# First pair's loads, masks and identity ahead of a branch, and its limits read by one load

## What was changed

A new class `Early` holds the first pair's buffers and the masks at fixed addresses. Their loads, the masks and the identity are issued ahead of the branch; the fast branch takes them over, and the general one waits for the loads and takes over the identity. The four limit words come as one input of 1x2 64-bit numbers and are read by one call. The masks are made in another order, with the identity last. The general branch, which is not executed with these inputs, is changed to match and not shown.

```diff
-        q_sb = [sb(f"q_sb{s}", [P, S]) for s in range(2)]
-        k_sb = [sb(f"k_sb{s}", [P, KS]) for s in range(2)]
-        v_sb = [sb(f"v_sb{s}", [P, T, P]) for s in range(2)]
+        q_sb = [early.q_sb, sb("q_sb1", [P, S])]
+        k_sb = [early.k_sb, sb("k_sb1", [P, KS])]
+        v_sb = [early.v_sb, sb("v_sb1", [P, T, P])]
 
         v_sink = [sb(f"v_sink{s}", [P, T - 2, P]) for s in range(2)]
         v_split = [sb(f"v_split{s}", [P, T - 2, P], F32R) for s in range(2)]
         w_raw = x_nat[2:6]
-        mask = sb("mask", [P, W])
-        mask1 = sb("mask1", [P, W])
-        mask0 = sb("mask0", [P, P])
+        mask, mask1, mask0 = early.mask, early.mask1, early.mask0
...
-                wait_count(sp, scores, SCORES * (n - 1))
-                sp.dma_start(q_sb[s][:], qT[bass.ds(n, 1)].rearrange("o p s -> (o p) s")).then_inc(q_in[s], 16)
-                sp.dma_start(k_sb[s][:], kT[bass.ds(n, 1)].rearrange("o p s -> (o p) s")).then_inc(k_in[s], 16)
-
-                wait_count(sp, sunk, 2 * n - 2)
-                sp.dma_start(v_sb[s][:], vP[bass.ds(n, 1)].rearrange("o p t d -> (o p) t d")).then_inc(v_in[s], 16)
+                if not (isinstance(n, int) and n == 0):
+                    wait_count(sp, scores, SCORES * (n - 1))
+                    sp.dma_start(q_sb[s][:], qT[bass.ds(n, 1)].rearrange("o p s -> (o p) s")).then_inc(q_in[s], 16)
+                    sp.dma_start(k_sb[s][:], kT[bass.ds(n, 1)].rearrange("o p s -> (o p) s")).then_inc(k_in[s], 16)
+
+                    wait_count(sp, sunk, 2 * n - 2)
+                    sp.dma_start(v_sb[s][:], vP[bass.ds(n, 1)].rearrange("o p t d -> (o p) t d")
+                                 ).then_inc(v_in[s], 16)
                 if isinstance(n, int) and n == 0:
                     sp.wait_ge(zeroed, 2)
...
             for s in range(2):
                 nc.gpsimd.memset(v_sink[s][:], 0.0).then_inc(zeroed, 1)
-            for m in (mask, mask1, mask0, ident, *(x.bitcast(F32) for x in sink_probs)):
-                nc.gpsimd.memset(m[:], 0.0).then_inc(zeroed, 1)
-            pool.wait_ge(zeroed, 8)
-
-            nc.gpsimd.affine_select(out=ident[:], in_=ident[:], compare_op=ALU.not_equal, fill=1.0, base=0,
-                                    pattern=[[-1, P]], channel_multiplier=1).then_inc(consts, 1)
-            for m, prev, own in ((mask, 0, OWN), (mask1, 0, OWN), (mask0, None, 0)):
-                if prev is not None:
-
-                    nc.gpsimd.affine_select(out=m[:, prev:prev + P], in_=m[:, prev:prev + P], compare_op=ALU.is_gt,
-                                            fill=-BIG / SCALE, base=0, pattern=[[1, P]],
-                                            channel_multiplier=-1).then_inc(consts, 1)
-
-                nc.gpsimd.affine_select(out=m[:, own:own + P], in_=m[:, own:own + P], compare_op=ALU.is_ge,
-                                        fill=-BIG / SCALE, base=0, pattern=[[-1, P]],
-                                        channel_multiplier=1).then_inc(consts, 1)
-            pool.wait_ge(consts, 6)
-
-            nc.gpsimd.memset(mask1[:, 0:NS], 0.0).then_inc(consts, 1)
-            nc.gpsimd.memset(mask1[:, P:OWN], -BIG / SCALE).then_inc(consts, 1)
-            nc.gpsimd.memset(mask0[:, 0:NS], 0.0).then_inc(consts, 1)
+            for x in sink_probs:
+                nc.gpsimd.memset(x.bitcast(F32)[:], 0.0).then_inc(zeroed, 1)
+            pool.wait_ge(zeroed, 4)
...
-            dve.wait_ge(consts, 9)
+            dve.wait_ge(masks_done, 3)
...
-            pe.wait_ge(consts, 1)
+            pe.wait_ge(ident_done, 2)
...
+class Early:
+
+
+
+    def __init__(self, nc, ctx):
+        self.q_sb = place(nc, "q_sb0", [P, S], F32, FIXED)
+        self.k_sb = place(nc, "k_sb0", [P, KS], F32, FIXED + 4 * S)
+        self.v_sb = place(nc, "v_sb0", [P, T, P], F32, FIXED + 4 * (S + KS))
+        at = FIXED + 4 * (2 * S + KS)
+        self.mask0 = place(nc, "mask0", [P, P], F32, at)
+        self.mask1 = place(nc, "mask1", [P, KEYS], F32, at + 512)
+        self.mask = place(nc, "mask", [P, KEYS], F32, at + 512 + 1056)
+        self.q_in, self.k_in, self.v_in, self.zeroed, self.masks_step, self.masks_done, self.ident_done = (
+            ctx.enter_context(nc.semaphore(n))
+            for n in ("q_in0", "k_in0", "v_in0", "early_zeroed", "masks_step", "masks_done", "ident_done"))
+
+    def sync(self, sp, qT, kT, vP):
+        sp.dma_start(self.q_sb[:], qT[0]).then_inc(self.q_in, 16)
+        sp.dma_start(self.k_sb[:], kT[0]).then_inc(self.k_in, 16)
+        sp.dma_start(self.v_sb[:], vP[0]).then_inc(self.v_in, 16)
+
+    def gpsimd(self, pool, ident):
+        low = -BIG * float(D) ** 0.5
+        own = P + FAST_SINK
+        for m in (self.mask0, self.mask1, self.mask):
+            pool.memset(m[:], 0.0).then_inc(self.zeroed, 1)
+        pool.memset(ident[:], 0.0).then_inc(self.ident_done, 1)
+        pool.wait_ge(self.zeroed, 3)
+
+        pool.affine_select(out=self.mask0[:], in_=self.mask0[:], compare_op=ALU.is_ge, fill=low, base=0,
+                           pattern=[[-1, P]], channel_multiplier=1).then_inc(self.masks_step, 1)
+        for m in (self.mask1, self.mask):
+            pool.affine_select(out=m[:, 0:P], in_=m[:, 0:P], compare_op=ALU.is_gt, fill=low, base=0,
+                               pattern=[[1, P]], channel_multiplier=-1).then_inc(self.masks_step, 1)
+            pool.affine_select(out=m[:, own:own + P], in_=m[:, own:own + P], compare_op=ALU.is_ge, fill=low,
+                               base=0, pattern=[[-1, P]], channel_multiplier=1).then_inc(self.masks_step, 1)
+        pool.wait_ge(self.masks_step, 5)
+        pool.memset(self.mask0[:, 0:FAST_SINK], 0.0).then_inc(self.masks_done, 1)
+        pool.memset(self.mask1[:, 0:FAST_SINK], 0.0).then_inc(self.masks_done, 1)
+        pool.memset(self.mask1[:, P:own], low).then_inc(self.masks_done, 1)
+        pool.wait_ge(self.ident_done, 1)
+        pool.affine_select(out=ident[:], in_=ident[:], compare_op=ALU.not_equal, fill=1.0, base=0,
+                           pattern=[[-1, P]], channel_multiplier=1).then_inc(self.ident_done, 1)
+
+
+def program(nc, qT, kT, vP, vS, w2, w3, conv, limits, out):
...
-        words = [x.bitcast(I32)[:, w:w + 1] for x in (n_sink, window) for w in range(2)]
-        sink_lo, sink_hi, window_lo, window_hi = [nc.values_load(w) for w in words]
+        early = Early(nc, ctx)
+        early.sync(nc.sync, qT, kT, vP)
+        early.gpsimd(nc.gpsimd, ident)
+        _, words = nc.values_load_multi_w_load_instructions(limits.bitcast(I32))
+        sink_lo, sink_hi, window_lo, window_hi = words
         differs = (sink_lo - FAST_SINK) | sink_hi | (window_lo - FAST_WINDOW) | window_hi
         with nc.If(differs == 0):
-            attention_fast(nc, qT, kT, vP, vS, w2, x_scr, w2h, w2l, ident, x_nat, x_in)
+            attention_fast(nc, early, qT, kT, vP, vS, w2, x_scr, w2h, w2l, ident, x_nat, x_in)
         with nc.Else():
-            attention_general(nc, qT, kT, vP, w2, n_sink, window, x_scr, w2h, w2l, ident, x_nat, x_in)
+            attention_general(nc, early, qT, kT, vP, w2, limits, x_scr, w2h, w2l, ident, x_nat, x_in)
...
-        "n_sink": np.asarray(inputs["n_sink"], np.int64).reshape(1, 1),
-        "window": np.asarray(inputs["window"], np.int64).reshape(1, 1),
+        "limits": np.asarray([inputs["n_sink"], inputs["window"]], np.int64).reshape(1, 2),
```

More of the change, by code:

```diff
@@ L62, in load_first_x, with attention_fast @@
         sp.dma_start(x_nat[t][:], x_scr[0, t * P:(t + 1) * P, :]).then_inc(x_in[t], 16)
-def attention_fast(nc, qT, kT, vP, vS, w2, x_scr, w2h, w2l, ident, x_nat, x_in):
+def attention_fast(nc, early, qT, kT, vP, vS, w2, x_scr, w2h, w2l, ident, x_nat, x_in):
     IT = PAIRS // 2
@@ L112, in attention_fast @@
         ps_o = [ps(f"ps_o{e}", [P, 512]) for e in range(2)]
-        q_in = [sem(f"q_in{s}") for s in range(2)]
-        k_in = [sem(f"k_in{s}") for s in range(2)]
-        v_in = [sem(f"v_in{s}") for s in range(2)]
+        q_in = [early.q_in, sem("q_in1")]
+        k_in = [early.k_in, sem("k_in1")]
+        v_in = [early.v_in, sem("v_in1")]
         v_sink_in = [sem(f"v_sink_in{s}") for s in range(2)]
@@ L119, in attention_fast @@
         x_out = [sem(f"x_out{s}") for s in range(2)]
-        consts = sem("consts")
+        masks_done, ident_done = early.masks_done, early.ident_done
         zeroed = sem("zeroed")
@@ L487, in _, with attention_general @@
             pv_sinks(PAIRS - 1, 1)
-def attention_general(nc, qT, kT, vP, w2, n_sink, window, x_scr, w2h, w2l, ident, x_nat, x_in):
+def attention_general(nc, early, qT, kT, vP, w2, limits, x_scr, w2h, w2l, ident, x_nat, x_in):
     SCALE = float(D) ** -0.5
@@ L533, in attention_general @@
         positions = sem("positions")
-        ident_done = sem("ident_done")
+        ident_done = early.ident_done
         keep_step = sem("keep_step")
@@ L556, in _ @@
         def _(sp):
-            for j, x in enumerate((n_sink, window)):
```

(10 more changed lines are left out.)

## The computation

```python
keep = (pos[None, :] < n_sink) | ((rel >= 0) & (rel < window))     # 4 and 128
scores = np.where(keep, q @ k.T / np.sqrt(D), -1e9)
a = np.exp(scores - max(scores)); a = a / (sum(a) + 1e-9)
x = a @ v                                   # B, S, H * D = 4, 768, 512

theta = x @ w_theta
u = x + w_tok_r @ (x * cos(theta)) + w_tok_i @ (x * sin(theta))
m = u + np.maximum(u @ w_ch, 0.0)

gate = sigmoid(causal convolution of m over 5 positions)
out = (gate * (m @ w_val)) @ w_out
```

## Where the time went without the edit

| what | before |
|---|---|
| time, median of 3 runs | 700.52 us (700.22 to 701.42) |
| the profiled execution, its own time | 701.32 us |
| its span | 699.5 us |
| PE busy | 663.9 us, 95% |
| DVE busy | 413.5 us, 59% |
| ACT busy | 290.2 us, 41% |
| POOL busy | 255.2 us, 36% |

### Profiler output for the unedited kernel

One profiled execution on the slowest core, in us unless ns is written; L12 is line 12 of the kernel. 1 busy time (PEld: TensorE's weight loads), 2 busy tenths in 40 slices (PEclk: granted clock), 3 DMA queues, 4 the chain that ended last, 5 costly groups with the idle time before them and its releaser, 6 DMA issues.

```text
span 699.5 us, 14189 instructions
## 1 busy us (share of the span) xinstructions
PE 663.9 (95%) x4096; PEld 589.5 (84%) x4096; DVE 413.5 (59%) x992; ACT 290.2 (41%) x759; POOL 255.2 (36%) x327
## 2 busy tenths in 40 slices
PE   3999999999936999999999999999999999999996
PEld 2888888888835888888888888889989999999995
DVE  2676777767516545464546445786984575576560
ACT  3766666676514323232323232443432442343331
POOL 3645454554302222221212121136553554445321
PEclk9999999999969999999999999999999999999999
DMA  5546556574330112332233223633152201211111
GB/s 174 179 155 211 163 194 193 167 231 154 94 115 24 54 49 87 116 110 56 79 117 108 60 75 120 197 106 105 35 163 76 90 32 61 90 48 42 46 45 46
DMA packets 60021, 74.60 MB, mean 107 GB/s; under 512 B 4176, under 2 KB 41040, under 8 KB 59984
## 3 DMA queue, kind: packets, MB, share of 16 engines
q1 hardware_dynamic: 59984, 74.15, 33.3%
HBM read 48.97 MB, written 25.17 MB: 106 GB/s over the span
## 4 chain that ended last, share of the span: by engine, by line
PE 67%; issue 2%; DVE 1%; DMA 1%; ACT 1%; POOL 0%; POOLq 0%; SPq 0%; DVEq 0%; ACTq 0%
PE acc L1357 29%; PE ps_p L1406 17%; PE ps_o L1445 10%; PE ps_th L1346 10%; PE ps_x L1335 2%; DMA x_res<-xT_scratch 1%; POOL g_lo L1034 0%; DVE k_big L1189 0%; DVE xT_lo L1178 0%; DVE k_big L1184 0%; ACT xT_raw L1061 0%; POOLq L742 0%; ACT xT_hi L1063 0%; DVE k_int L1187 0%; DVE u_sb L1224 0%
## 5 line engine op out<-in xcount | busy, mean ns | idle before, releaser
L1002 POOL TENSOR_TENSOR z_lo<-z_raw,z_hi 128x512 fp32r<-128x512 f32 x48 | 62.6, 1325 | 216.1 <-ACT z_hi L1076 216.1
L1357 PE MATMUL acc<-w2h,z_hi 128*128 128x512 f32 (+1 forms) x384 | 131.2, 342 | 0.0
L1357 PE MATMUL acc<-w2h,z_lo 128*128 128x512 f32 (+1 forms) x384 | 129.3, 337 | 0.0
L1357 PE MATMUL acc<-w2l,z_hi 128*128 128x512 f32 (+1 forms) x384 | 129.3, 337 | 0.0
L277 ACT ACTIVATE probs<-masked,neg_max 128x260 f32<-128x260 f32 (+1 forms) x192 | 92.7, 484 | 59.2 <-DVE neg_max L326 58.9
L326 DVE CUSTOM_DVE_ANT_0 masked<-ps_s,mask 128x260 f32<-128x260 f32 (+1 forms) x192 | 69.4, 403 | 54.6 <-PE ps_s L401 50.7
L1357 PEld LDWEIGHTS acc<-w2h,z_lo 128*128 128x128 f32 x384 | 72.8, 190 | 8.0
L1357 PEld LDWEIGHTS acc<-w2l,z_hi 128*128 128x128 f32 x384 | 72.9, 190 | 7.8
L1357 PEld LDWEIGHTS acc<-w2h,z_hi 128*128 128x128 f32 x384 | 72.9, 190 | 7.8
L1178 DVE TENSOR_TENSOR xT_lo<-ps_x,xT_hi 128x512 fp32r<-128x512 f32 x24 | 16.6, 690 | 94.9 <-ACT xT_hi L1063 94.9
L443 PE MATMUL ps_o<-v_sb,probsT 128*128 128x64 f32 x384 | 66.4, 268 | 0.0
(11 more groups left out here) (93 smaller groups left out, 1464.8 us busy)
## 6 DMA issues: line engine op xcount, KB each, us to landing
k_sb<-kT SPq DMA_DIRECT2D x16, 396.0 KB, 5.1
q_sb<-qT SPq DMA_DIRECT2D x16, 384.0 KB, 4.7
v_sb<-vP SPq DMA_DIRECT2D x16, 384.0 KB, 3.4
x_scratch<-x_sb SPq DMA_DIRECT2D x16, 384.0 KB, 4.2
x_nat<-x_scratch SPq DMA_DIRECT2D x24, 256.0 KB, 2.8
xT_scratch<-xT_raw SPq DMA_DIRECT2D x24, 256.0 KB, 2.2
x_res<-xT_scratch SPq DMA_DIRECT2D x24, 256.0 KB, 3.0
uT_scratch<-u_sb SPq DMA_DIRECT2D x24, 256.0 KB, 2.7
```

Source lines behind the costliest of these rows:

```text
L1002: nc.gpsimd.tensor_tensor(z_lo[s % ZR][:, part, :], z_raw[:, part, :], z_hi[s % ZR][:, part, :].bitcast(F32), ALU.subtract).then_inc(z_lo_ ...
L1357: last = nc.tensor.matmul(bank, l, r, start=first and s == 0 and m == 0 and a == 0, stop=s == T - 1 and m == 1 and a == 2, skip_group_chec ...
```

## A guess before measuring

It took TensorE, busy 95% of the span once scores start, as the bound: starting 6.5 us earlier, less about 1.3 lost at the second pair, gains 5.2; 700.5 less 5.2 is 695.3 us, between 693.8 and 698.2.

## Timing with the edit

Change in run time: -0.56%.

The changed kernel takes 695.27 us at the median of 12 runs (693.92 to 700.46), the kernel before 699.93 us in its 12 runs beside it. The ratio is 0.9944, 95% interval 0.992 to 0.9968: faster by 0.3 to 0.8%. The profiled execution took 698.34 us, its span is 696.5 us (before: 701.32 and 699.5), so it is one of the slower ones of its kernel.

The account below looks back on a forecast made before the run.

Parts of the forecast that it names:

- 5.2 us of that kept: Whole kernel: of TensorE's 6.5 us earlier start about 1.3 is lost, a gain of 5.2 us.
- the read as a fixed cost: Ahead of the branch: one read instead of four brings TensorE's branch to 3 or 4 us.
- TensorE starts 6.5 us earlier: First product, before at 11.64 us: keys issued at about 0.4 to 0.9 land near 5.1, so 6.5 us earlier.
- that wait: TensorE's wait before its first product: the first keys, landing near 5.1 us, still end it last.
- GpSimd's branch at 5.5 to 6.5 us: Start of GpSimd: about 3 us of masks' work now ahead of its branch, put at 5.5 to 6.5.
- the second pair's keys issued near 8.5: DMA queue: these keys stand behind the sink values, zeroed behind GpSimd's branch; issued near 8.5 us, against 10.58 before.
- Those keys land 5.1 us after their issue, at 13.6: Second pair's keys: median load of 5.1 us gives 13.6, wanted at 13.0; contention may add to the wait.
- 1.3 us taken off the lead: Second pair: about 1.3 of the 6.5 us lead lost as TensorE waits for keys, contention perhaps adding.
- The strongest way to slower: Ahead of the branch: loads delay code fetch, masks add; second keys land after 20, about 702 us; slower by over 0.2%: 0.03.
- the 6.6 us ahead of the branch: Before GpSimd's block at 7.27: about 6.6 us of reading four words and branching on each engine.

Follow-up runs that it names:

- two later batches: The changed kernel run again unchanged beside other kernels: medians 696.56 us (ratio to before 0.9946) and 697.26 us (ratio 0.9947).

## Looking back

### Why the time came out as predicted, and which of its reasons held

The prediction gave 695.3 us, and 695.27 was measured. The direction and the size of the gain were right, and so was its place ahead of the first product. That the two numbers agree to 0.03 us is luck: the prediction took 5.2 us off 700.52, and the measured difference is 4.66 us from 699.93, then 3.85 and 3.73 us in two later batches. It had TensorE start 6.5 us earlier, because the first pair's loads and the identity no longer wait for the branch, and 5.2 us of that kept. The earlier start came. But the part of it that the early loads bring was lost again behind it, and what remained is what the single read brings by itself.

**The main cause is the single read of the limits.** Before, every engine made eight register reads from memory ahead of the branch; the changed kernel makes two. With the single read alone, loads and masks left behind the branch, the branch came at 2.70 us instead of 7.08, the first product at 7.19 instead of 11.64, the last product of attention 4.66 us earlier, and the time was 0.9937 of before (0.9923 to 0.995). The whole change measured 0.9944 (0.992 to 0.9968). With four reads put back and the rest of the change kept, the time was 1.0013 of before (0.9991 to 1.0035). Six reads fewer for 4.38 us is 0.73 us each, an estimate that takes all reads as equal. The Trainium skill, page "DMA: Bandwidth & Descriptors", section "Latency and other measured facts", gives about 600 ns as the floor of one such read; the traces are a little above it.

**Loads and masks ahead of the branch, as this change places them, add nothing that can be measured to the single read, and with four reads either alone costs.** With one read the four combinations lie between 0.9937 and 0.9948; the intervals leave room for about 2 us either way. With four reads, the loads ahead alone gave 1.0022 of before (1.0011 to 1.0033), the masks ahead alone 1.0023 (1.0003 to 1.0043), both together 1.0013 (0.9991 to 1.0035), which is not clear of no change. Two costs stand against their gain:

- The reads are slower while loads are in flight. Eight reads ended at 7.08 us without loads, and at 9.18 with the first pair's loads ahead; two reads at 2.70 and at 3.25 to 3.67. With the masks ahead but not the loads the eight ended at 7.08 again, so it is the loads. The prediction took the read as a fixed cost. The same section of the Trainium skill says that the latency of an HBM access rises from 0.2 us on average to 2 us at high load; the delay seen here has that direction, and no run measured a single read.
- The masks hold back GpSimd, which zeroes the sink buffers behind its branch, and the second pair's keys stand behind that on the queue. GpSimd's branch is at 5.97 in the changed kernel, at 2.69 with the single read alone.

**Step by step.**

- TensorE starts 6.5 us earlier: right, 6.81 in the profile. The keys do end that wait, at 4.83.
- GpSimd's branch at 5.5 to 6.5 us, the second pair's keys issued near 8.5: 5.97 and 9.16, about right.
- That 8.5 does not follow from its own branch time: before, 3.31 us lay between GpSimd's first zeroing and the issue, which from 5.5 to 6.5 gives 8.8 to 9.8.
- Those keys land 5.1 us after their issue, at 13.6, and contention may add to this: the addition was the larger part. TensorE went on at 15.88, 6.7 us after the issue, and 6.0 and 5.3 us after it in two other executions. The DMA engines are full from 12 to 17 us, with the sink values and weights ahead of the keys. The prediction had taken the median of the whole kernel for a load in the busiest stretch.
- 1.3 us taken off the lead, where its own times give 0.6 and the rest stands for contention: too small in two of three executions. TensorE waited 2.94, 2.13 and 0.79 us in three profiled executions, and the granted clock fell behind the first two of these waits. In the first, the second pair's scores and transposes took 1.67 and 1.80 us instead of 0.93 and 1.09, another 1.45 us. The lead kept at the end of attention was 2.24, 2.68 and 5.00 us, against the 5.2 forecast. The fall of the clock behind the wait is a cost that the prediction did not have.
- The strongest way to slower was that the 6.6 us ahead of the branch are mostly the fetch of code, that loads ahead of the branch delay it, and that the masks come on top. The first part is wrong: six reads fewer took 4.38 us off. The delay and the masks did take place, but what was delayed was the reads, by 0.6 to 1.0 us where two are left and by about 2 us where there are eight. With the four reads kept, the loads alone or the masks alone make the kernel slower than before. With one read both cost less than the read brings.

**What was left lying.** With the second pair's queries and keys issued first behind the branch the time was 0.9926 of before (0.9908 to 0.9944). With all of the first pair's loads and the second pair's queries and keys ahead of the branch, and the first sink buffer zeroed first, it was 0.9911 (0.9896 to 0.9926) and 0.9919 (0.9905 to 0.9933). That is 2.2 us under the changed kernel and 2.3 us under the single read alone, each at the median beside it, with intervals that just overlap. So loads ahead of the branch probably do bring something once no later load is left behind. Starting TensorE still earlier with the masks late gave 0.9931: in that run its products ran slowly for longer, and the earlier start was given back.

**What stays open.** That the reads are what the loads delay is argued from the times of the branch, since no trace shows a read; whether they meet the loads in HBM or on the way there was not tried. How much of the spread of the changed kernel (693.92 to 700.46 us) comes from the second pair's wait is not separated either, since only three executions of it were profiled.

### What to carry to other kernels

Registers read from memory ahead of a branch are on the path of every engine: count them, and read all words with one call. Whatever is put ahead of such reads, loads or an engine's own work, delays the branch on that engine, so ask which later load stands behind it. When a change has several parts, run each alone: here two of the three parts cost time by themselves, and the total hid it. And ask of a forecast that came true whether its steps did.

### What the runs showed of the hardware

Near the end TensorE waits 2.3 us for GpSimd's `g_lo`, before the change (until 686.3 us) and after it (until 683.3). In some executions the clock falls behind this wait, in others it does not. The windows (busy us and instructions of PE, PEld, DVE, ACT, POOL; then granted clock, DMA share, GB/s) of the changed kernel's first profile, and then of its second:

```profile
684.00:688.00 4.00, 4.00 (x12) 3.11 (x12) 0.00 (x0) 0.34 (x1) 0.00 (x0) 0.57 0.01 4
```

```profile
684.00:688.00 4.00, 4.00 (x19) 3.29 (x18) 0.00 (x0) 0.59 (x1) 0.00 (x0) 1.00 0.09 33
```

Twelve products in the same 4 us against nineteen. From the first product of the channel stage to the last product of the kernel it is 212.2 us in the one and 210.6 in the other: 1.7 us of difference, as large as what separates many of these kernels, and nothing to do with the change. So a difference under about 2 us has to be read from intervals over several runs and not from one span.

At the start TensorE's products are slow, in the kernel before too (median 637 ns for its first scores). The changed kernel's first scores (min, median and max in ns, then the first and last start in us):

```profile
L383 PE MATMUL ps_s<-k_sb,q_sb x16: 417/637/797, 4.8 to 8.1; 64*128 64x260 f32 x12, 64*128 64x128 f32 x4
```

Over the rest of attention the median is 379 ns, and the granted clock of the first stretch is recorded as 1.00, at odds with these durations: where the recorded clock is 0.50, behind the wait at the second pair, the median of the same products is 606 ns. The Trainium skill, page "TensorE: Matmul & The Clock Gate", section "What's actually happening", says that "the default state is throttled, and activity releases the throttle"; the durations agree with it, the recorded clock does not. How long the slow phase lasts differs between executions (from first to second pair 8.87 and 10.48 us in two profiles of one kernel, without a wait for keys in either), so a start that is 2 us earlier is not always kept.

Register reads from memory took about 0.73 us each with no loads in flight (an estimate: 4.38 us for six), and the branch behind eight of them came 2.1 us later, at 9.18 instead of 7.08 us, with 1.2 MB of loads that were done before 6 us.
